# Large expert of a fused attention and mixture-of-experts kernel: blocks of 512 tokens in two parts of the middle width, and another order for the small experts' lanes

## The chip, the cores and the metric

One core of a Trainium2 chip. The metric is the device time of one execution in microseconds (us), as the median of the runs shown. Engines: PE is TensorE (its weight loads are listed apart as PEld), DVE is VectorE, ACT is ScalarE, POOL is GpSimd, SP is SyncE. All tensors are fp32. The matrix products run on the type fp32r, each as three passes over a rounded part and a rest (hi·hi, hi·lo, lo·hi).

## The reference

Masked attention over 4 x 8 heads of 576 tokens with head width 64, then a feed-forward with a SoLU and a layer norm (512 to 1024 to 512), then a mixture of eight experts with one expert per token:

```
x  = attention(q, k, v)                      # 2304 tokens x 512
h  = x @ w_in;  solu = h * softmax(h)
x2 = (layernorm(solu) * g_ln) @ w_out        # 2304 x 512
logits = x2 @ w_gate + modality_bias[modality_id]
e_idx  = argmax(logits);  gate = softmax(logits)[e_idx]
for e in range(8):                           # the experts
    mask = e_idx == e
    out[mask] = gate[mask] * (relu(x2[mask] @ w1[e]) @ w2[e])
```

Each w1[e] is 512 x 1024, each w2[e] is 1024 x 512.

## The kernel before

The program has three stages. Attention runs to about 130 us. The feed-forward loops over 18 tiles of 128 tokens to about 360 us; line 610 holds its matmuls, 512 columns wide, twelve to a half of the up product. The experts make up the rest, and the change lies there.

After four tiles the kernel chooses the expert with the most tokens so far, the large one ("lead"), and loads its weights. That expert is computed for every token, and only the rows that belong to it are scattered to the output. The other experts ("small") are computed on gathered tokens, in tiles that have two lanes of 64 tokens each; a lane works through its own list of experts (entries), and `starts` tells in which tile an entry begins.

The large expert works in 9 blocks of 256 tokens (`BLK`), block 0 inside the last two slots of the feed-forward loop. A block on PE is `lead_up` four times, then `lead_down` twice. `lead_up(o, n)` (line 993) makes two chunks of 128 of the middle width: two chains of 12 matmuls of 256 columns (line 1010) into the two halves of one PSUM bank, and there are two such banks (`lead_h_ps`). ACT takes each bank with a relu and rounds it (`lead_round_h`, line 1058), DVE makes the rest (`lead_rest_h`, line 1070); PE may overwrite a bank only when DVE is done with it (`lhl_ready`). `lead_down(o, tt)` (line 1014) gives 128 tokens of output from all eight chunks: 24 matmuls of 512 columns (line 1025) into `lead_y_ps[tt]`. ACT scales that with the gate (`lead_take_y`, line 1065) into one of two buffers `lead_y`, and POOL scatters it to HBM (`lead_scatter`, line 1081). DVE stages the block's row numbers first (`lead_stage_scatter`, line 1076), once the scatters of the block before have landed. The next block's x is rounded by ACT and its rest made by DVE (lines 1042 and 1048) after the last up of the block.

Beside blocks 1 and 2 DVE works out the routing of the small experts, each engine strictly in program order: `place` (from line 1364), counts and entries (lines 1496 to 1522), `place_tokens` (1377 to 1390), `build_slots(0)` (1403 to 1411), the metadata (1532 to 1557, ending in `meta_ready`, for which SP's loads of the small experts' weights wait), `build_slots(1)` and `(2)`. PE sums each of the three builds with six matmuls (`sum_slots`, line 1654): the first after block 2's ups, the second between its two `lead_down`, the third behind them. After blocks 3, 4 and 5 come the small experts' tiles (`run_tile`, lines 1689 to 1711; the first token tile is turned by `turn(0)` between block 5's ups and downs), then blocks 6, 7 and 8, and the end.

Of the kernel before, what the change touches and what calls it, by code (L numbers as in the profile page):

```python
# [20 lines left out]
def fused_kernel(nc, q, k, v, w_in, w_out, g_ln, modality, w_gate, modality_bias, w1, w2, out):  # L35
# [27 lines left out]
    with ctx:  # L63
# [19 lines left out]
        lnT_lo = sb("lnT_lo", FF, F32R)  # L83
        x_hi = sb("x_hi", 2 * DM, F32R)
        x_lo = sb("x_lo", 2 * DM, F32R)
        xT = sb("xT", KC * T)
# [80 lines left out]
        lead_sidx = sb("lead_sidx", 2, I32)  # L167
# [68 lines left out]
        htok_ps, hT_ps, xgT_ps, y_ps = pair0, pair1, bank[2], bank[3]  # L236
        lead_h_ps = [pair0[:, 0:HALF], pair0[:, HALF:2 * HALF]]
        lead_y_ps = [bank[0], bank[1]]
# [82 lines left out]
        lscattered = sem("lscattered")  # L321
# [360 lines left out]
        def solu_tile(dve, t):  # L682

            if inside(t, -1):
                rest_x(dve, t + 1)
            solu_scale(dve, t)
            if at(t, NT - 1):
                lead_rest_x(dve, 0, 0)
                lead_rest_x(dve, 0, 1)
            solu_stats(dve, t)  # L690
            solu_centre(dve, t)
# [240 lines left out]
        BLOCKS = T // BLK  # L932
        ENTRIES_AT = 6
# [59 lines left out]
        def lead_up(pe, o, n):  # L993

            if n == 0:
                pe.wait_ge(lxl_ready, 2 * o + 1)
                if static(o) and o == 0:
                    pe.wait_ge(lead_split, PIECES)
                    pe.wait_ge(solu_link, 5 * (NT - 1) + 3)
            wait(pe, lhl_ready, 4 * o + n - 1)  # L1000
            for jj in range(2):
                j = 2 * n + jj
                passes = 0
                for c in range(KC):
                    if j == 0 and c == KC // 2:
                        pe.wait_ge(lxl_ready, 2 * o + 2)
# [7 lines left out]
        def lead_down(pe, o, tt):  # L1014

            if static(o) and o == 0:
                pe.wait_ge(x2T_kept, NT)
            wait(pe, ly_out, 2 * o + tt - 1)
            for j in range(FC):
                if tt == 0 and j % 2 == 0:  # L1020
                    pe.wait_ge(lhl_ready, 4 * o + j // 2 + 1)
# [7 lines left out]
        def lead_x_cols(o, half):  # L1029

            src = xT[:, half * KC // 2 * T:(half + 1) * KC // 2 * T].rearrange("p (c n) -> p c n", c=KC // 2)
            return src[:, :, bass.ds(o * BLK, BLK)], slice(half * HALF, (half + 1) * HALF)

        def lead_round_x(act, o, half):
            if half == 0:
                act.wait_ge(x2T_kept, 2 * o + 2)
                if static(o) and o == 0:
                    act.wait_ge(h_ready, NT)
                else:
                    act.wait_ge(lhid_ready, 4 * o)  # L1040
            src, cols = lead_x_cols(o, half)
            act.copy(x_hi[:, cols].rearrange("p (c n) -> p c n", c=KC // 2), src).then_inc(lxh_ready, 1)

        def lead_rest_x(dve, o, half):
            dve.wait_ge(lxh_ready, 2 * o + half + 1)
            src, cols = lead_x_cols(o, half)
# [3 lines left out]

        def lead_round_h(act, o, n):
            act.wait_ge(lhid_ready, 4 * o + n + 1)
            if static(o) and o == 0:
# [4 lines left out]
            act.activation(lead_h_hi[n], lead_h_ps[n % 2], ACT.Relu).then_inc(lhh_ready, 1)  # L1058

        def lead_take_y(act, o, tt):  # L1060
            act.wait_ge(ly_ready, 2 * o + tt + 1)
            act.wait_ge(lsidx_ready, o + 1)
            if static(o) and o == 0:
                act.wait_ge(x2_stored, 16 * NT)
            act.activation(lead_y[tt], lead_y_ps[tt][:, :], ACT.Copy,  # L1065
                           scale=tok_pair[:, bass.ds(4 * o + 2 * tt + 1, 1)]).then_inc(ly_out, 1)

        def lead_rest_h(dve, o, n):
            dve.wait_ge(lhh_ready, 4 * o + n + 1)
            dve.scalar_tensor_tensor(out=lead_h_lo[n], in0=lead_h_ps[n % 2], scalar=0.0,  # L1070
                                     in1=lead_h_hi[n].bitcast(F32), op0=ALU.max, op1=ALU.subtract).then_inc(lhl_ready, 1)

        def lead_stage_scatter(dve, o):

            wait(dve, lscattered, 32 * o)
            dve.tensor_scalar(lead_sidx[:, :], lead_rows[:, bass.ds(2 * o, 2)], 0.0, None, ALU.add).then_inc(lsidx_ready, 1)

        def lead_scatter(pool, o, tt):
            pool.wait_ge(ly_out, 2 * o + tt + 1)
            pause(pool)  # L1080
            pool.indirect_dma_start(out=out, out_offset=bass.IndirectOffsetOnAxis(ap=lead_sidx[:, tt:tt + 1], axis=0),  # L1081
                                    in_=lead_y[tt], in_offset=None, bounds_check=T - 1, oob_is_err=False).then_inc(lscattered, 16)

        def lead_block_pe(pe, o):
            for n in range(4):
                lead_up(pe, o, n)
            lead_down(pe, o, 0)
            lead_down(pe, o, 1)

        def lead_block_act(act, o):  # L1090
            for n in range(4):
                lead_round_h(act, o, n)
            if not (static(o) and o == BLOCKS - 1):
                lead_round_x(act, o + 1, 0)
                lead_round_x(act, o + 1, 1)
            lead_take_y(act, o, 0)
            lead_take_y(act, o, 1)

        def lead_block_dve(dve, o):
            for n in range(4):  # L1100
                lead_rest_h(dve, o, n)
            lead_stage_scatter(dve, o)
            if not (static(o) and o == BLOCKS - 1):
                lead_rest_x(dve, o + 1, 0)
                lead_rest_x(dve, o + 1, 1)

        def lead_block_pool(pool, o):
            lead_scatter(pool, o, 0)
            lead_scatter(pool, o, 1)


        def solu_pe(pe):
# [55 lines left out]
            def ranks():  # L1168

                pe.wait_ge(hot_ready, 2)  # L1170
                pe.matmul(lgT_ps[:, 0:NE], before[:, :], hot[:, :], start=True, stop=True)
                pe.matmul(lgT_ps[:, NE:2 * NE], ones_bf[:, :], hot[:, :], start=True, stop=True,
                          skip_group_check=True).then_inc(rank_ready, 1)

            def slot(t):
                if at(t, NT):
                    lead_up(pe, 0, 0)
# [3 lines left out]
                    lead_up(pe, 0, 1)  # L1181
# [7 lines left out]
                if at(t, NT + 1):  # L1189
                    lead_up(pe, 0, 2)  # L1190
                    turn_logits(3)
                    turn_x2(t - 2)
                    lead_up(pe, 0, 3)
                    gate_logits(4)
                    lead_down(pe, 0, 0)
                    turn_logits(4)
                    lead_down(pe, 0, 1)
# [29 lines left out]
        def solu_act(act):  # L1227
# [34 lines left out]
            def slot(t):  # L1262
# [4 lines left out]
                if at(t, NT):  # L1267
                    lead_round_h(act, 0, 0)
                    take_logits(1)
                if at(t, NT + 1):  # L1270
                    take_logits(3)
                    lead_round_h(act, 0, 2)
# [9 lines left out]
                if at(t, NT - 1):  # L1282
                    lead_round_x(act, 0, 0)
                    lead_round_x(act, 0, 1)
                if at(t, NT):
                    lead_round_h(act, 0, 1)
                    take_logits(2)
                if at(t, NT + 1):
                    lead_round_h(act, 0, 3)
# [7 lines left out]
            lead_round_x(act, 1, 0)  # L1297
            lead_round_x(act, 1, 1)
            exp_gates(2, SNAP, NT)
            lead_take_y(act, 0, 0)  # L1300
            lead_take_y(act, 0, 1)
            lead_block_act(act, 1)


        def solu_dve(dve):
# [50 lines left out]
            def place():  # L1356
# [8 lines left out]
                step(dve.tensor_tensor_scan(run_n, not_first[:, :], lgT_ps[:, NE:2 * NE], 0.0, ALU.mult, ALU.add))  # L1365
                step(dve.tensor_tensor(rank_of, run_n, lgT_ps[:, NE:2 * NE], ALU.subtract))
                step(dve.tensor_tensor(rank_of, rank_of, lgT_ps[:, 0:NE], ALU.add))
# [48 lines left out]
            def take_slots():  # L1416
# [3 lines left out]
                dve.tensor_copy(slots[:, 0:n], lg_ps[:, 0:n])  # L1420
                link(dve.tensor_copy(slots[:, NS:NS + n], lg_ps[:, n:2 * n]), place_link, 15)
                link(dve.tensor_tensor(slots[:, NS:NS + n], slots[:, NS:NS + n], lg_ps[:, 2 * n:3 * n], ALU.add),
                     place_link, 16)

            def slot(t):
                if at(t, NT):
                    lead_rest_h(dve, 0, 0)
                if at(t, NT + 1):
                    lead_rest_h(dve, 0, 2)
# [8 lines left out]
                if at(t, NT):  # L1438
                    lead_rest_h(dve, 0, 1)
                    take_logits(1)  # L1440
                    take_logits(2)
                if at(t, NT + 1):
                    take_logits(3)
                    lead_rest_h(dve, 0, 3)
# [29 lines left out]
            def rows_of_lead():  # L1474
# [4 lines left out]
                dve.wait_ge(rows_link, 2)  # L1479

# [3 lines left out]
            lead_stage_scatter(dve, 0)  # L1484
            lead_rest_x(dve, 1, 0)
            lead_rest_x(dve, 1, 1)
            gates(2, SNAP, NT)
            for n in range(4):
                lead_rest_h(dve, 1, n)
            lead_stage_scatter(dve, 1)  # L1490
            lead_rest_x(dve, 2, 0)
            lead_rest_x(dve, 2, 1)
# [31 lines left out]
            lead_rest_h(dve, 2, 0)  # L1524
            place_tokens()
            lead_rest_h(dve, 2, 1)
            build_slots(0)
            lead_rest_h(dve, 2, 2)
            lead_rest_h(dve, 2, 3)
            lead_stage_scatter(dve, 2)  # L1530
# [31 lines left out]
            build_slots(1)  # L1562
            lead_rest_x(dve, 3, 0)
            lead_rest_x(dve, 3, 1)
            build_slots(2)
            take_slots()


        def solu_pool(pool):
# [38 lines left out]
            lead_block_pool(pool, 0)  # L1608
            lead_block_pool(pool, 1)
# [34 lines left out]
        def experts_pe(pe):  # L1644
# [3 lines left out]
            lead_block_pe(pe, 1)  # L1648
# [258 lines left out]
```

## Time and profile before

| what | us |
|---|---|
| median of 3 runs (lowest, highest) | 602.59 (602.17, 603.0) |
| span of the profiled execution | 600.1 |
| PE busy in it | 579.2 (97%) |
| DVE, ACT, POOL busy | 314.8, 226.3, 152.6 |

The median lies 2.5 us above the span of the profiled execution. Busy times of PE are not added up here: neighbouring matmuls overlap in the records (each lasts longer than the step from its start to the next start). The steps from start to start are what counts; the chain of waits prints them as stretches of so many matmuls.

### The profile page before, as it was taken

What the parts mean: (1) busy time and instruction counts of PE and PEld (TensorE: products, weight loads), DVE (VectorE), ACT (ScalarE), POOL (GpSimd) and SP (SyncE); (2) the same over time, 40 slices, a digit from 0 to 9 for tenths busy, and PEclk for the clock granted to TensorE, in tenths of its full rate; (3) what the DMA queues carried; (4) which work ended last, traced back from release to release, by engine and by line L of the source; (5) the groups of instructions that cost most, each with busy time, mean ns of one, the idle gap of its engine ahead of it and who ended that gap; (6) DMA issues with size and microseconds to landing.
All of it is one profiled execution on the core that took longest, in us unless ns stands there. A gap on an engine that the chain in (4) does not pass through costs nothing.

```text
span 600.1 us, 11053 instructions
## 1 busy us (share of the span) xinstructions
PE 579.2 (97%) x3555; PEld 475.8 (79%) x3556; DVE 314.8 (52%) x746; ACT 226.3 (38%) x709; POOL 152.6 (25%) x170
## 2 busy tenths in 40 slices
PE   5999999999999999999999999998999999999995
PEld 4777777768888788888888878987989974499894
DVE  5999999875666666665666623258212011130210
ACT  3788888743323333434343322212122221121120
POOL 5666666650101111234222300110000111101001
PEclk9999999999999999999999999999999999999999
DMA  9667777300000071000000000000960116300000
GB/s 178 155 165 171 176 173 192 80 21 19 17 17 36 17 276 41 18 23 29 17 17 17 35 2 18 33 35 1 368 244 17 49 36 215 128 8 34 15 17 35
DMA packets 68876, 47.22 MB, mean 79 GB/s; under 512 B 54744, under 2 KB 56760, under 8 KB 68848
## 3 DMA queue, kind: packets, MB, share of 16 engines
q1 hardware_dynamic: 64560, 40.49, 23.3%
q0 software_dynamic: 1920, 5.77, 2.6%
q10 hardware_dynamic: 2368, 0.59, 0.6%
q8 instruction: 17, 0.28, 0.2%
q14 instruction: 11, 0.09, 0.1%
HBM read 37.40 MB, written 9.96 MB: 79 GB/s over the span
## 4 chain that ended last, share of the span: by engine, by line
PE 91%; DVE 5%; issue 1%; DMA 1%; ACT 0%; POOL 0%; ACTq 0%; DVEq 0%; POOLq 0%
PE pair L1010 17%; PE bank L610 16%; PE pair L610 16%; PE bank L1025 16%; PE pair L743 5%; PE pair L771 3%; PE pair L1118 3%; PE pair L727 3%; PE pair L1711 2%; PE pair L1689 2%; PE pair L741 2%; PE bank L754 2%; PE bank L1138 1%; DVE arena L868 1%; DVE work L898 1%
## 5 line engine op out<-in xcount | busy, mean ns | idle before, releaser
L1010 PE MATMUL pair<-x_hi,lead_hi 128*128 128x256 f32 x288 | 82.1, 285 | 0.0
L1010 PE MATMUL pair<-x_lo,lead_hi 128*128 128x256 f32 x288 | 81.6, 283 | 0.0
L1010 PE MATMUL pair<-x_hi,lead_lo 128*128 128x256 f32 x288 | 81.6, 283 | 0.0
L1588 POOL TENSOR_TENSOR rstd<-ln_small 128x1 f32 (+1 forms) x18 | 25.4, 1411 | 169.3 <-DVE ln_small L678 169.3
L1081 POOL DMA_INDIRECT out<-work,lead_sidx x18 | 17.9, 992 | 187.6 <-ACT work L1065 156.4
L610 PE MATMUL pair<-w_hi,x_hi 128*128 128x512 f32 x144 | 58.7, 407 | 0.1
L610 PE MATMUL pair<-w_hi,x_lo 128*128 128x512 f32 x144 | 56.5, 393 | 0.0
L610 PE MATMUL bank<-w_hi,lnT_hi 128*128 128x512 f32 x144 | 56.3, 391 | 0.0
L1010 PEld LDWEIGHTS pair<-x_hi,lead_hi 128*128 128x128 f32 x288 | 55.3, 192 | 1.3 <-issue 0.8
L610 PE MATMUL pair<-w_lo,x_hi 128*128 128x512 f32 x144 | 56.2, 390 | 0.0
L610 PE MATMUL bank<-w_lo,lnT_hi 128*128 128x512 f32 x144 | 56.1, 390 | 0.0
L610 PE MATMUL bank<-w_hi,lnT_lo 128*128 128x512 f32 x144 | 56.1, 390 | 0.0
L1010 PEld LDWEIGHTS pair<-x_lo,lead_hi 128*128 128x128 f32 x288 | 55.3, 192 | 0.3
L1010 PEld LDWEIGHTS pair<-x_hi,lead_lo 128*128 128x128 f32 x288 | 55.3, 192 | 0.0
L1070 DVE SCALAR_TENSOR_TENSOR lead_h<-pair,lead_h 128x512 fp32r<-128x512 f32 x18 | 12.5, 692 | 77.4 <-ACT lead_h L1058 77.2
L1025 PE MATMUL bank<-lead_hi,lead_h 128*128 128x512 f32 x144 | 47.9, 394 | 0.0
L811 ACT ACTIVATE work<-pair,neg_max 96x128 f32<-96x128 f32 (+2 forms) x128 | 44.4, 363 | 4.3 <-DVE neg_max L877 3.3
L743 PE MATMUL pair<-arena 128*96 128x256 f32 (+2 forms) x176 | 45.8, 379 | 0.0
L1314 DVE TENSOR_TENSOR lnT_lo<-pair,lnT_hi 128x512 fp32r<-128x512 f32 x36 | 23.2, 686 | 40.8 <-ACT lnT_hi L1245 40.8
L868 DVE COPY arena<-pair 64x192 f32<-64x192 f32 (+2 forms) x142 | 40.3, 334 | 4.4 <-PE pair L727 3.7
L575 POOL TENSOR_TENSOR work<-work,row_stats 96x512 f32<-96x512 f32 (+2 forms) x32 | 32.0, 1001 | 38.8 <-DVE row_stats L890 38.8
L1065 ACT ACTIVATE work<-bank,tok_pair 128x512 f32<-128x512 f32 x18 | 12.4, 688 | 77.1 <-PE bank L1025 75.4
(239 smaller groups left out, 1211.7 us busy)
## 6 DMA issues: line engine op xcount, KB each, us to landing
entry<-in_moe_w SPq DMA_DIRECT2D x12, 1024.0 KB, 9.9
arena<-in_q SPq DMA_DIRECT2D x32, 144.0 KB, 2.8
x_dram<-work SPq DMA_DIRECT2D x18, 256.0 KB, 2.0
arena<-in_moe_w SPq DMA_DIRECT2D x8, 512.0 KB, 7.7
arena<-in_k SPq DMA_DIRECT2D x28, 144.0 KB, 3.1
arena<-in_v SPq DMA_DIRECT2D x16, 144.0 KB, 2.2
work<-in_v SPq DMA_DIRECT2D x16, 135.0 KB
arena<-in_moe_w_in SPq DMA_DIRECT2D x8, 256.0 KB, 3.2
```

The lines of the kernel that those rows point to most:

```text
L575: pool.tensor_tensor(block, block, row_inv[g % 3][0:rows, 0:n].unsqueeze(2).to_broadcast([rows, n, keys]), ALU.mult).then_inc(normed, 1)
L610: ins = pe.matmul(ps[:, cols], a, b, start=first and n == 1, stop=last and n == 3 * len(lhs))
L727: ins = pe.transpose(ps[:, j * JR:(j + 1) * JR], tokens, ident[0:JR, 0:JR])
L743: ins = pe.matmul(score_ps[g % 2][0:rows, n * 2 * keys:(n + 1) * 2 * keys], q_cols(local, t), k_cols(local, t), start=False, stop=(t == ti ...
L771: ins = pe.matmul(o_ps[g % 2][hh * D:(hh + 1) * D, n * rows:(n + 1) * rows], v_tile(local, t, hh), probs_T[g % 2][0:keys, at_:at_ + rows], ...
L811: ins = act.activation(probs[g % 3][0:rows, cols], score_ps[g % 2][0:rows, cols], ACT.Exp, bias=neg_max[g % 2][0:rows, n:n + 1], accum_out ...
L868: ins = dve.tensor_copy(dst, src)
L1010: ins = pe.matmul(lead_h_ps[n % 2][:, jj * BLK:(jj + 1) * BLK], a[:, w], b[:, x], start=(passes == 1), stop=(passes == 3 * KC))
L1025: ins = pe.matmul(lead_y_ps[tt][:, :], a, b[:, w], start=(j == 0 and n == 0), stop=(j == FC - 1 and n == 2))
L1118: ins = pe.transpose(lnT_ps[:, c * P:(c + 1) * P], first_or(t, solu0, solu)[:, c * P:(c + 1) * P], ident[:, :])
L1314: dve.tensor_tensor(lnT_lo[:, cols], lnT_ps[:, cols], lnT_hi[:, cols].bitcast(F32), ALU.subtract).then_inc(lnl_ready, 1)
L1588: pool.tensor_tensor(rstd[:, bass.ds(t, 1)], var_eps, minus_half, ALU.pow).then_inc(rstd_ready, 1)
```

## The change

The large expert's block 0 stays as it is (256 tokens). The remaining 2048 tokens become four blocks of 512 tokens (`BIG`, o = 0 to 3). An up product is now one chain of 12 matmuls of 512 columns for one chunk of the middle width (`big_up`). The middle width is done in two halves: four ups, then the downs of these four chunks for all four token parts, then the same with the other four chunks. So four outputs (`lead_y_ps`, four PSUM banks) stay open over the block. The rounded x lies where `x_hi` and `x_lo` lay together (`big_x`), the rest of x is written over x itself (`xT_rest`, the same memory as `xT`).

With it moves: the gathered tokens' and the small experts' output banks, the banks of the ranks and the slot sums; the row numbers of all 18 token tiles are staged once, so ACT and no longer DVE waits for a scatter to land before its buffer is reused, one semaphore for each of the two buffers. `sum_slots` stands in block 0 (twice, amid the second half's downs) and in block 1 (once, behind the first half's ups). DVE's order is place, entries, `place_tokens`, `build_slots(0)`, the rest of block 0, `build_slots(1)`, metadata, `build_slots(2)`. The small experts' tiles come after block 2, with `turn(0)` ahead of the last 12 matmuls of it, and one block follows. `starts` is no longer a running sum in each lane: an entry begins no sooner than the other lane's entry ahead of it.

```diff
+        BIG = HALF
+        BIGS = (T - BLK) // BIG
+        BIG_T = BIG // P
+        ENTRIES_AT = 3
...
+            wait(act, lscattered[tile % 2], 16 * (tile // 2))
+            act.activation(lead_y[tile % 2], lead_y_ps[tt][:, :], ACT.Copy,
+                           scale=tok_pair[:, 2 * tile + 1:2 * tile + 2]).then_inc(ly_out, 1)
...
+        def big_rest_x(dve, o, c):
+            dve.wait_ge(lxh_ready, 2 + KC * o + c + 1)
+            src, hi = big_x_cols(o, c)
+            dve.tensor_tensor(xT_rest[:, src], xT[:, src], hi.bitcast(F32), ALU.subtract).then_inc(lxl_ready, 1)
...
+        def big_up(pe, o, j):
+            pe.wait_ge(lhl_ready, relu_rows(o, j) - 1)
+            passes = 0
+            for c in range(KC):
+                if j == 0:
+                    pe.wait_ge(lxl_ready, 2 + KC * o + c + 1)
+                w = slice(c * F + j * P, c * F + (j + 1) * P)
+                src, hi = big_x_cols(o, c)
+                for a, b in ((lead_hi, hi), (lead_hi, xT_rest[:, src]), (lead_lo, hi)):
+                    passes += 1
+                    ins = pe.matmul(lead_h_ps[j % 2], a[:, w], b, start=(passes == 1), stop=(passes == 3 * KC))
+            ins.then_inc(lhid_ready, 1)
+
+        def big_down(pe, o, tt, rows):
+            for j in rows:
+                if tt == 0:
+                    pe.wait_ge(lhl_ready, relu_rows(o, j) + 1)
+                if j == 0:
+                    pe.wait_ge(ly_out, min(2, tt + 1) if o == 0 else 2 + BIG_T * (o - 1) + tt + 1)
+                hi, lo = (x[j % 4][:, tt * P:(tt + 1) * P] for x in (lead_h_hi, lead_h_lo))
+                w = slice(KC * F + j * DM, KC * F + (j + 1) * DM)
+                for n, (a, b) in enumerate(((hi, lead_hi), (hi, lead_lo), (lo, lead_hi))):
+                    ins = pe.matmul(lead_y_ps[tt][:, :], a, b[:, w],
+                                    start=(j == 0 and n == 0), stop=(j == FC - 1 and n == 2))
+            if rows[-1] == FC - 1:
+                ins.then_inc(ly_ready, 1)
...
+        def big_first_downs(pe, o, half):
+            for rows in (range(4 * half, 4 * half + 3), range(4 * half + 3, 4 * half + 4)):
+                for tt in range(2):
+                    big_down(pe, o, tt, rows)
+
+        def big_last_down(pe, o, half, tt):
+            big_down(pe, o, tt, range(4 * half, 4 * half + 4))
...
+        def big_block_act(act, o):
+            for n in range(FC):
                 lead_round_h(act, o, n)
+            if o < BIGS - 1:
+                for c in range(KC):
+                    big_round_x(act, o + 1, c)
+            for tt in range(BIG_T):
+                lead_take_y(act, o, tt)
...
-            for lane in range(2):
-                cols = slice(lane * LANE_E, (lane + 1) * LANE_E)
-                order(dve.tensor_tensor_scan(incl[:, cols], ones8[:, cols], ent_tiles[:, cols], 0.0, ALU.mult, ALU.add))
-            order(dve.tensor_tensor(starts, incl, ent_tiles, ALU.subtract))
+            one = lambda x, n: x[:, n:n + 1]
+            order(dve.memset(starts, 0.0))
+            order(dve.tensor_copy(one(starts, 1), one(ent_tiles, 0)))
+            order(dve.tensor_tensor(one(starts, LANE_E + 1), one(ent_tiles, LANE_E), one(starts, 1), ALU.max))
+            for p in range(2, LANE_E):
+                for mine, other in ((p, LANE_E + p - 1), (LANE_E + p, p)):
+                    order(dve.scalar_tensor_tensor(out=one(starts, mine), in0=one(starts, mine - 1), scalar=one(ent_tiles, mine - 1),
+                                                   in1=one(starts, other), op0=ALU.add, op1=ALU.max))
+            order(dve.tensor_tensor(incl, starts, ent_tiles, ALU.add))
...
+            big_ups(pe, 0, 0)
+            big_downs(pe, 0, 0)
+            big_ups(pe, 0, 1)
+            big_first_downs(pe, 0, 1)
             sum_slots(0)
+            big_last_down(pe, 0, 1, 2)
+            big_last_down(pe, 0, 1, 3)
             sum_slots(1)
+            big_ups(pe, 1, 0)
             sum_slots(2)
+            big_downs(pe, 1, 0)
+            big_ups(pe, 1, 1)
+            big_downs(pe, 1, 1)
...
+            big_ups(pe, last, 1)
             pe.wait_ge(meta_ready, 1)
+            big_first_downs(pe, last, 1)
+            big_last_down(pe, last, 1, 2)
+            pe.wait_ge(ly_out, 2 + BIG_T * last + 1)
             turn(0)
+            big_last_down(pe, last, 1, 3)
```

## Rows read from the trace of the kernel before

**Rows 1.** The page: span; shares of the chain that ended last, by engine and line.

```profile
span 600.1 us, 11053 instructions
...
PE 91%; DVE 5%; issue 1%; DMA 1%; ACT 0%; POOL 0%; ACTq 0%; DVEq 0%; POOLq 0%
PE pair L1010 17%; PE bank L610 16%; PE pair L610 16%; PE bank L1025 16%; PE pair L743 5%; PE pair L771 3%; PE pair L1118 3%; PE pair L727 3%; PE pair L1711 2%; PE pair L1689 2%; PE pair L741 2%; PE bank L754 2%; PE bank L1138 1%; DVE arena L868 1%; DVE work L898 1%
```

**Rows 2.** Chain in order of time, matmuls: start us, length us, engine, line, count.

```profile
292.31 2.73 PE pair L610 x12
...
376.96 11.57 PE pair L1010 x96
388.53 10.91 PE bank L1025 x48
```

**Rows 3.** The granted clock (PEclk), 525.51 to 593.24 us: window, length, busy by engine.

```profile
525.51:593.24 67.73, 67.69 (x433) 61.49 (x432) 12.10 (x23) 12.66 (x22) 5.86 (x6) 1.00 0.05 20
```

**Rows 4.** PE's timeline at the second slot sum: start, length, line, [idle <- releaser].

```profile
416.73 0.39 PE L1025 MATMUL bank<-lead_hi,lnT_lo 128*128 128x512 f32 x1
418.95 0.88 PE L1654 MATMUL pair<-slot_col,slot_lo 128*128 128x120 f32 x6 [1.82 <-DVE slot_col L1411]
```

**Rows 5.** Chain in order of time, from the third slot sum to PE's end.

```profile
425.37 0.61 PE pair L1654 x6
...
470.89 11.51 PE pair L1010 x96
482.84 10.91 PE bank L1025 x48
493.75 7.02 PE pair L1689 x32
...
509.70 6.87 PE pair L1689 x32
...
525.51 11.94 PE pair L1010 x96
...
582.29 10.92 PE bank L1025 x48
```

**Rows 6.** Timelines of ACT and DVE: one drain of an up bank (of 36).

```profile
431.84 0.60 ACT L1058 ACTIVATE lead_h<-pair 128x512 fp32r<-128x512 f32 x1 [2.28 <-PE pair L1010]
432.47 0.69 DVE L1070 SCALAR_TENSOR_TENSOR lead_h<-pair,lead_h 128x512 fp32r<-128x512 f32 x1 [2.19 <-ACT lead_h L1058]
```

**Rows 7.** Timelines of ACT and DVE: x of the next block, 256 tokens.

```profile
389.06 1.13 ACT L1042 CAST x_hi<-xT 128x512 fp32r<-128x512 f32 x2
389.87 1.29 DVE L1048 TENSOR_TENSOR x_lo<-xT,x_hi 128x512 fp32r<-128x512 f32 x2
```

**Rows 8.** DVE's timeline: the routing, first and last operation of its pieces.

```profile
391.07 0.23 DVE L1364 TENSOR_SCALAR not_first<-not_first 128x144 f32<-128x144 f32 x1
...
396.59 0.17 DVE L1522 SCALAR_TENSOR_TENSOR first_slot<-ld,first_slot 128x8 f32<-128x8 f32 x1
403.05 0.69 DVE L1070 SCALAR_TENSOR_TENSOR lead_h<-pair,lead_h 128x512 fp32r<-128x512 f32 x1 [6.29 <-ACT lead_h L1058]
...
407.02 0.95 DVE L1403 TENSOR_TENSOR slot_lo<-iota_row,tok_f 128x768 fp32r<-128x768 f32 x1
...
412.29 0.17 DVE L1532 TENSOR_SCALAR ld<-ld 128x8 f32<-128x8 f32 x1
...
416.29 0.95 DVE L1403 TENSOR_TENSOR slot_lo<-iota_row,tok_f 128x768 fp32r<-128x768 f32 x1
```

**Rows 9.** Chain in order of time: the two steps behind PE's end.

```profile
593.24 0.70 ACT work L1065
594.80 0.97 POOL out L1081
```

**Rows 10.** The scatters of line 1081, us from the issue's start to landing.

```profile
DMA to landing us min/median/max: 2.6/2.7/6.7
```

**Rows 11.** The page's DMA issues: loads of the small experts' weights.

```profile
entry<-in_moe_w SPq DMA_DIRECT2D x12, 1024.0 KB, 9.9
```

More of the change, by code:

```diff
@@ L83, in fused_kernel @@
         lnT_lo = sb("lnT_lo", FF, F32R)
+        with nc.sbuf_tensor("big_x", [P, 4 * DM], F32R) as big_x:
+            pass
         x_hi = sb("x_hi", 2 * DM, F32R)
         x_lo = sb("x_lo", 2 * DM, F32R)
+        with nc.sbuf_tensor("xT_rest", [P, KC * T], F32R) as xT_rest:
+            pass
         xT = sb("xT", KC * T)
@@ L320, in fused_kernel @@
         ly_out = sem("ly_out")
-        lscattered = sem("lscattered")
+        lscattered = [sem(f"lscattered{n}") for n in range(2)]
         w1_in = [[sem(f"w1_in{b}_{part}") for part in range(2)] for b in range(2)]
@@ new lines, in big_ups, with big_downs @@
+        def big_ups(pe, o, half):
+            for j in range(4 * half, 4 * half + 4):
+                big_up(pe, o, j)
+        def big_first_downs(pe, o, half):
[4 more added lines that the diff above has]
+            big_down(pe, o, tt, range(4 * half, 4 * half + 4))
+        def big_downs(pe, o, half):
+            big_first_downs(pe, o, half)
+            for tt in range(2, BIG_T):
+                big_last_down(pe, o, half, tt)
@@ new lines, in big_block_pe, with big_block_dve @@
+        def big_block_pe(pe, o):
+            for half in range(2):
+                big_ups(pe, o, half)
+                big_downs(pe, o, half)
+        def big_block_act(act, o):
+            for n in range(FC):
+                lead_round_h(act, o, n)
+            if o < BIGS - 1:
[3 more added lines that the diff above has]
+                lead_take_y(act, o, tt)
+        def big_block_dve(dve, o):
+            for n in range(FC):
+                lead_rest_h(dve, o, n)
+            if o < BIGS - 1:
+                for c in range(KC):
+                    big_rest_x(dve, o + 1, c)
@@ L1112, in solu_pe, with big_block_pool @@
+        def big_block_pool(pool, o):
+            for tt in range(BIG_T):
+                lead_scatter(pool, o, tt)
         def solu_pe(pe):
@@ L1296, in solu_act @@
             slots_of(act, slot)
-            lead_round_x(act, 1, 0)
-            lead_round_x(act, 1, 1)
+            for c in range(KC):
+                big_round_x(act, 0, c)
             exp_gates(2, SNAP, NT)
-            lead_take_y(act, 0, 0)
-            lead_take_y(act, 0, 1)
-            lead_block_act(act, 1)
+            lead_take_y(act, None, 0)
+            lead_take_y(act, None, 1)
+            big_block_act(act, 0)
         def solu_dve(dve):
@@ L1751, in relu @@
                 act.activation(h_tok[:, cols], htok_ps[:, cols], ACT.Relu).then_inc(hid_out, 1)
-            for n in range(4):
-                lead_round_h(act, ENTRIES_AT - 1, n)
-            lead_round_x(act, ENTRIES_AT, 0)
-            lead_round_x(act, ENTRIES_AT, 1)
+            last = ENTRIES_AT - 1
+            for n in range(FC):
+                lead_round_h(act, last, n)
+            for c in range(KC):
+                big_round_x(act, ENTRIES_AT, c)
+            lead_take_y(act, last, 0)
+            lead_take_y(act, last, 1)
             take_x(0)
-            lead_take_y(act, ENTRIES_AT - 1, 0)
-            lead_take_y(act, ENTRIES_AT - 1, 1)
+            lead_take_y(act, last, 2)
+            lead_take_y(act, last, 3)
             with act.Fori(0, tiles_total(act)) as s:
@@ L1763, in experts_act @@
                 take_x(s + 1)
-            with act.Fori(ENTRIES_AT, BLOCKS - 1) as o:
-                lead_block_act(act, o)
-            lead_block_act(act, BLOCKS - 1)
+            for o in range(ENTRIES_AT, BIGS):
+                big_block_act(act, o)
         def experts_dve(dve):
-            with dve.Fori(3, ENTRIES_AT - 1) as o:
-                lead_block_dve(dve, o)
+            for n in range(4, FC):
+                lead_rest_h(dve, 1, n)
+            for c in range(KC):
+                big_rest_x(dve, 2, c)
             def ids(s):
@@ L1811, in experts_dve @@
                 stage_scatter(s + 1)
[L1813 to L1815 removed]
+            for o in range(ENTRIES_AT, BIGS):
+                big_block_dve(dve, o)
         def experts_pool(pool):
[L1818 to L1819 removed]
+            big_block_pool(pool, 1)
             def gather(s):
```

250 lines of the change are left out of this document (111 added, 139 removed).

## The prediction

> **What bounds the kernel now.** I read the shares of the chain that ended last first: 91% of it is PE, and the large expert's two matmul lines hold a third of the span, L1010 (ups) 17% and L1025 (downs) 16% [rows 1]. So time is gained only where PE's stretches get shorter or its holes close. Then the chain in order of time, for the step of one matmul. 96 matmuls of 256 columns take 11.57 and 11.51 us, 0.120 each [rows 2, 5]; 48 of 512 columns take 10.91 us, 0.227 each [rows 2]. Twice the columns cost 1.89 times as much: about 13 ns of every matmul do not depend on its width. The granted clock is 1.00 over the last three blocks, the upper of its two levels (2.4 GHz) [rows 3]. Last PE's timeline, for its holes: from block 1 to the end I find one, at the second slot sum. The last down matmul starts at 416.73, the next would follow 0.23 us later, and PE waits for DVE's `slot_col` until 418.95 [rows 4]. The drain of an up bank, 0.60 us on ACT and 0.69 on DVE, fits into the 2.88 us that PE fills the other bank [rows 6].
>
> **The ups.** Nothing changes before 376.96 but the banks of the ranks, so the sum starts there. Block 0 keeps its form. Eight blocks of 256 become four of 512: 768 matmuls of 256 columns become 384 of 512, the same columns, half as many instructions and weight loads. A new up is a chain of 12 matmuls of 512 columns into one bank; the feed-forward has that very shape, 2.73 us [rows 2]. Four blocks of eight ups are 32 x 2.73 = 87.4 us, against 8 x 11.51 = 92.1: 4.7 gained. Bounds: 0.227 x 12 = 2.72 (0.3 us better in sum), and twice the narrow step, 2.88 (no gain); I take 2.73, from the same shape.
>
> Here the Trainium skill speaks against the change ("TensorE: Matmul & The Clock Gate", section "Wait — 56ns, not 53.3ns?"): it gives the fixed part of a warm matmul as about 2.5 ns. By that 384 fewer matmuls would give back only 1.0 us, an estimate from that page, and the time below would be 3.7 us higher. The rows have both widths in this kernel, and they show 13 ns.
>
> **The downs** keep number and width: 8 x 10.91 = 87.3 us [rows 2]. Only the order differs: two parts of a half run rows 0 to 2 first, so that the fourth chunk has 18 x 0.227 = 4.1 us for a drain of 0.60 + 0.69 us plus the hand-overs, some 1.4 us [rows 6]. Up j still waits for the drain of up j-2, and has 2.73 us for it.
>
> **The slot sums.** A sum that finds its builds ready costs 0.61 us [rows 5]; the second of before cost 2.0 us of waiting and 0.88 instead of 0.61, so 2.25 can be gained [rows 4]. Is DVE in time in the new order? The fourth drain of block 0 ends near 389.2. From there: place and entries, 391.07 to 396.76, 5.7 us; five operations more for the lanes' step, at the 5.7/23 = 0.25 us that one takes there, 1.2 us; `place_tokens`, at most 407.02 - 403.66 less a drain of 0.61, 2.7 us; a build, 416.29 to 418.95, 2.7 us [rows 4, 8]. DVE is through near 401.5. Queued behind are the drains of block 0's second half: PE needs the first of them before up 6, at 404.2, so it may begin at 403.5; 2 us to spare. PE asks for the first sum only at 415.2. After it (415.8) DVE makes `build_slots(1)`, done at 418.5; PE asks at 421.2, since 24 down matmuls stand between. The metadata follow (412.29 to 416.29, 4.0 us [rows 8]) and end near 422.5, then two drains of block 1 and `build_slots(2)`, done at 431.3; PE asks at 432.8. The smallest margin is 1.4 us, and I take no wait: three sums, 1.8 us.
>
> `meta_ready` comes 6 us later than before, and behind it SP's loads for the small experts: eight of the twelve [rows 11] can start at once. Their first user, the first tile, moves from 493.75 [rows 5] to about 510, so this cost is covered by 80 us of large blocks.
>
> **The edits at nothing.** Rounding x and its rest: four pieces of 0.57 and of 0.65 us [rows 7], 2.3 and 2.6 us, start behind the eighth up and hide under 10.9 us of downs. For the first new block ACT can begin when block 0's last up ends, and the first piece is due at 376.96 as now. Writing the rest over x is the same operation. The nine staging operations of DVE become one.
>
> **The new wait of ACT.** ACT waits for a scatter before it reuses one of two buffers, four times a block, and behind it stand the other `lead_take_y` and the next block's drains, for which PE waits at that block's third up. Let E be the end of a block on PE. The four outputs are ready at E-6.1, E-5.5, E-2.7 and E. From ACT's start to POOL's issue are 1.56 us [rows 9], from there to landing 2.7 [rows 10]. So the first lands at E-1.9 and the second, behind it on ACT and POOL, at E-0.6. The third goes 0.9 us later than it could, the fourth at E as soon as it is ready. PE needs ACT for the next block's first drain at E+2.7. No cost, and the end is as late behind PE as now.
>
> **The small experts' tiles.** Lines 1689 to 1711 are unchanged, 493.75 to 525.51: two passes, 31.8 us, and 0.4 us on leaving the loop (11.94 against 11.51) [rows 5]. `turn(0)` costs 0.44 (482.84 less 470.89 + 11.51). Its new wait, for the first output of block 2, is met 3 us earlier, with 12 matmuls queued behind it. On POOL the second gather now stands behind two scatters; the pass needs it 7 us after it begins. The new `starts` could lengthen the walk; twelve loads are three entries of four parts [rows 11], two passes [rows 5] mean one entry alone in a lane, of at most two tiles, and two of one tile in the other. With these the new rule begins every entry where the old one did.
>
> **The sum.** From 376.96: ups 87.4 + downs 87.3 + sums 1.8 + turn 0.4 + tiles 31.8 + leaving 0.4 = 209.1; PE ends at 586.1. Before it ended at 582.29 + 10.92 = 593.2 [rows 5]; the same terms there are 92.1 + 87.3 + 4.1 + 0.4 + 31.8 + 0.4 = 216.1 of 216.25, so the count is complete. Gain 7.15: 4.7 from the width, 2.25 from the hole, 0.2 unassigned. Span 600.1 - 7.15 = 592.95; the median lies 2.5 above the span; 595.4.
>
> **Rivals.**
> *DVE stays late.* Routing still shares DVE with the drains; should the chain run 2 us longer than summed, PE waits at a sum or a drain as it does now. For it: this is today's one hole. Against: margins of 1.4 to 14 us. Price as now, 2.2 us: 597.6.
> *The width gives less.* Should a wide up matmul in this place cost two narrow ones, 0.240 us, nothing of the 4.7 comes: 600.1. Against: the feed-forward's 2.73 for twelve [rows 2]. By the Trainium skill's 2.5 ns ("TensorE: Matmul & The Clock Gate", section named above) the time would be 599.1, an estimate from that page; both widths in the rows speak against it.
> *Scatters block ACT (slower).* With a landing of L us after the issue the fourth output starts at E-3.3+L, and PE is held in the next block once that passes E+3.4, so from L = 6.7 on. The slowest landing is 6.7, others 2.7 [rows 10]. The loss is (L-6.7) at each of the two passages between neighbouring new blocks and (L-3.3) at the end; slower than before from L = 8.4; at 9 us 10.3 lost: 605.7. Against: the blocks' ends lie away from the loads.
> *A third tile pass (slower).* If an entry begins later by the new rule, a pass of 15.9 us (509.70 - 493.75 [rows 5]) is added: 611.3. The counts above exclude it.
>
> **How the numbers follow.** Forecast 595.4: 0.82. DVE late: 0.09. Less from the width: 0.04. Scatters: 0.03. Third pass: 0.02. The range takes the forecast with its bounds (0.3 us better up rate, 0.5 us either way for the tiles, whose waits I did not resolve) down to 594.6, and DVE late up to 598.0. A difference under 0.2% (1.2 us) can't be told from no change. Faster: 0.82 + 0.09 + most of 0.04 = 0.94; same 0.02, for several small losses together; slower 0.04, the last two.
>
> **What would show it.** In the changed kernel: 12 up matmuls in 2.73 us; no PE hole over 0.5 us at line 1654's sums; all builds done before PE comes; the first tile pass near 510; PE's end near 586 with 6.9 us behind it; L1689 in two passes. Wrong are the ups if 12 take over 2.8 us; wrong is the cover if PE waits for DVE's up drains, or if ACT's third and fourth output of a block start more than 3 us after PE's end.

## The result and the profile after

| | before | after |
|---|---|---|
| median | 602.41 (602.17 to 603.0) | 594.74 (594.51 to 594.89) |
| ratio | | 0.987 [0.9858, 0.9882] |
| span of the profiled execution | 600.1 | 593.1 |
| matmuls of PE | 3555 | 3171 |
| first up behind block 0 (us) | 376.96 | 376.59 |
| ACT takes the last output (us) | 593.24 | 585.88 |
| the stretch between these two | 216.28 | 209.29 |

The prediction had 595.4, with 594.6 to 598.0 around it. The last row is the one to compare kernels by. I call it the expert stretch: it holds all that the change touches, and its start leaves out the attention stage, whose length differs by up to 0.9 us between executions.

First the shares of the chain, as in [rows 1] (columns: engine, tile, line, share). Line 1108 is the wide up, 1003 block 0's narrow one, 1121 the down, 1017 block 0's down.

```profile
span 593.1 us, 10093 instructions
...
PE 91%; DVE 5%; DMA 2%; issue 1%; POOL 0%; ACT 0%; ACTq 0%; POOLq 0%; DVEq 0%
PE bank L601 17%; PE pair L601 16%; PE pair L1108 14%; PE bank L1121 7%; PE pair L1121 6%; PE pair L734 5%; PE pair L762 3%; PE pair L1178 3%; PE pair L718 3%; PE bank L1778 2%; PE pair L1756 2%; PE pair L732 2%; PE bank L745 2%; PE pair L1003 2%; PE bank L1017 2%; PE bank L1198 1%
```

PE holds 91% as before; it was and is the bound. The chain in order of time shows where it got shorter (start us, length us, what).

```profile
376.59 10.97 PE pair L1108 x48
387.56 5.44 PE bank L1121 x24
393.00 5.44 PE pair L1121 x24
398.44 10.88 PE pair L1108 x48
409.32 5.44 PE bank L1121 x24
414.76 0.61 PE pair L1717 x6
415.38 5.56 PE pair L1121 x24
420.94 0.61 PE pair L1717 x6
421.55 11.00 PE pair L1108 x48
432.55 0.61 PE pair L1717 x6
...
509.94 7.02 PE pair L1756 x32
...
525.90 6.87 PE pair L1756 x32
...
534.62 7.10 PE bank L1778 x32
...
546.71 0.70 DVE lead_h L1056
547.45 5.75 PE pair L1108 x24
```

48 matmuls of the wide ups take 10.88 us, 2.72 for the twelve of one up, 0.2267 each: the feed-forward's step of [rows 2], and 21.76 us a block where the two narrow blocks took 2 x 11.51 [rows 5]. The three slot sums cost 0.61 us each and PE waits at none; the hole of [rows 4] is gone. Two tile passes of the same length as in [rows 5] begin 16 us later. The last two rows were not foreseen: behind the tiles the chain leaves PE, a drain on DVE starts only at 546.71, and PE goes on at 547.45. That is a small hole: from the tiles' end at 541.72 to 553.21 these 48 up matmuls take 11.49 us in place of 10.88.

### The profile page after: what moved, and what is told of

Its sections match the earlier page's. It is cut to its first block, busy times and chain, and to the rows that moved or that the text cites. A ratio compares the mean times of both kernels' runs of the same rounds, so it can differ in the third digit from the quotient of the medians.

```text
span 593.1 us, 10093 instructions
## 1 busy us (share of the span) xinstructions
PE 573.8 (97%) x3171; PEld 455.4 (77%) x3172; DVE 315.4 (53%) x743; ACT 227.2 (38%) x709; POOL 153.7 (26%) x170
## 4 chain that ended last, share of the span: by engine, by line
PE 91%; DVE 5%; DMA 2%; issue 1%; POOL 0%; ACT 0%; ACTq 0%; POOLq 0%; DVEq 0%
PE bank L601 17%; PE pair L601 16%; PE pair L1108 14%; PE bank L1121 7%; PE pair L1121 6%; PE pair L734 5%; PE pair L762 3%; PE pair L1178 3%; PE pair L718 3%; PE bank L1778 2%; PE pair L1756 2%; PE pair L732 2%; PE bank L745 2%; PE pair L1003 2%; PE bank L1017 2%; PE bank L1198 1%
## 5 line engine op out<-in xcount | busy, mean ns | idle before, releaser
L1056 DVE SCALAR_TENSOR_TENSOR lead_h<-pair,lead_h 128x512 fp32r<-128x512 f32 x18 | 12.5, 692 | 73.3 <-ACT lead_h L1052 73.3
L1108 PE MATMUL pair<-big_x,lead_hi 128*128 128x512 f32 x128 | 50.2, 392 | 0.1
L1108 PE MATMUL pair<-big_x,lead_lo 128*128 128x512 f32 x128 | 49.8, 389 | 0.0
L1108 PE MATMUL pair<-xT_rest,lead_hi 128*128 128x512 f32 x128 | 49.8, 389 | 0.0
L1052 ACT ACTIVATE lead_h<-pair 128x512 fp32r<-128x512 f32 x18 | 10.8, 600 | 91.8 <-PE pair L1108 87.4
L734 PEld LDWEIGHTS pair<-arena 128*96 128x96 f32 (+2 forms) x176 | 30.2, 175 | 5.7
L868 DVE TENSOR_REDUCE neg_max<-pair 96x4 f32<-96x512 f32 (+3 forms) x48 | 29.5, 615 | 7.9 <-PE pair L734 7.6
L718 PE MATMUL pair<-ident,arena 96*128 96x96 f32 x188 | 24.8, 258 | 8.2 <-DMA arena<-in_k 5.9
L601 PEld LDWEIGHTS bank<-w_hi,lnT_hi 128*128 128x128 f32 x144 | 27.0, 188 | 7.2 <-issue 1.7
```

Of the source, the lines that this page charges most:

```text
L601: ins = pe.matmul(ps[:, cols], a, b, start=first and n == 1, stop=last and n == 3 * len(lhs))
L718: ins = pe.transpose(ps[:, j * JR:(j + 1) * JR], tokens, ident[0:JR, 0:JR])
L734: ins = pe.matmul(score_ps[g % 2][0:rows, n * 2 * keys:(n + 1) * 2 * keys], q_cols(local, t), k_cols(local, t), start=False, stop=(t == ti ...
L868: dve.tensor_reduce(neg_max[g % 2][0:rows, 0:n], score_ps[g % 2][0:rows, 0:n * keys].rearrange("p (n c) -> p n c", n=n), AX.X, ALU.max, ne ...
L1108: ins = pe.matmul(lead_h_ps[j % 2], a[:, w], b, start=(passes == 1), stop=(passes == 3 * KC))
```

## The experiments

One number per kernel carries the comparison, the expert stretch of its profiled execution. Where the clock does not fall, repeats of one kernel agree within 0.03 us:

| kernel | stretch | what it is |
|---|---|---|
| before (four profiles) | 216.25 to 216.28 | |
| e2_sums | 214.16 | before, slot sums asked for later |
| e1_narrow | 214.08 | after, narrow ups |
| after, a0_again | 209.29, 209.32 | |
| e3_scan | 209.27 | after, old lane starts |
| e4_dve_late | 211.55 | after, 3.5 us more on DVE |
| e5_exit | 208.91 | after, no wait behind the tiles |
| e6_four_y | 209.29 | after, four output buffers |
| e7_both | 208.90 | e5 and e6 |
| e8_two_sums and its repeats e8_look3, e8_look1, e8_look2 | 212.14; 212.11, 213.71, 214.89 | after, two sums in a row |

**The width alone, undone** (e1_narrow):

```diff
-                    ins = pe.matmul(lead_h_ps[j % 2], a[:, w], b, start=(passes == 1), stop=(passes == 3 * KC))
+            for jj in range(2):
+                part = slice(jj * BLK, (jj + 1) * BLK)
...
+                        ins = pe.matmul(lead_h_ps[j % 2][:, part], a[:, w], b[:, part],
+                                        start=(passes == 1), stop=(passes == 3 * KC))
```

> The changed kernel with one thing undone: each up of a 512-token block is made of two chains of 12 matmuls of 256 columns in place of one chain of 512. Order, waits and everything else stay. Theory (the width is worth some 13 ns a matmul, and that is most of the gain): an up takes 24 x 0.120 = 2.88 us instead of 2.72, 32 ups cost 5.1 us more, time 594.7 + 5.1 = 599.8, and the slot sums still find their builds ready. Rival (the gain comes from the order of the work, the width only changes how the same columns are counted): under 1.5 us more, below 596.3.

Measured 599.46 (599.33 to 599.63), ratio 0.9947 [0.993, 0.9964]. The chain of it: 96 narrow up matmuls in place of 48 wide ones, 11.51 to 11.58 us in place of 10.88 to 11.00.

```profile
398.74 11.51 PE pair L1110 x96
410.26 5.47 PE bank L1124 x24
415.72 0.61 PE pair L1720 x6
```

The stretch is 4.79 us longer. 384 matmuls more for the same columns: 12.5 ns each. In a block away from the tiles it is 0.63 us for 48, or 13.1 ns (11.51 against 10.88); the ups behind the tiles lose less here than in the changed kernel (11.78 us, 0.27 over the step, against 0.61). Each matmul saved takes its weight load with it, and no run tells the two apart. So the width is worth 4.8 us, and the rival that the order makes the gain falls.

**The hole alone, closed in the kernel before** (e2_sums):

```diff
             sum_slots(0)
             lead_down(pe, 2, 0)
+            lead_down(pe, 2, 1)
             sum_slots(1)
-            lead_down(pe, 2, 1)
+            lead_up(pe, 3, 0)
             sum_slots(2)
-            with pe.Fori(3, ENTRIES_AT - 1) as o:
+            for n in range(1, 4):
+                lead_up(pe, 3, n)
+            lead_down(pe, 3, 0)
+            lead_down(pe, 3, 1)
+            for o in range(4, ENTRIES_AT - 1):
                 lead_block_pe(pe, o)
```

> The kernel before with one thing changed: PE's second slot sum stands behind block 2's second down, the third behind the first up of block 3, which is written out for it. Width and blocks stay as before. Theory (the hole at line 1654 was worth 2.25 us and closes when PE asks later): 602.4 - 2.2 = 600.2, no wait of PE at line 1654. Rival (DVE is the true limit there and PE meets it at the next drain): the wait turns up at an up of block 3 and the time stays within 0.5 us of 602.4.

Measured 599.64 (599.14 to 599.95), ratio 0.9947 [0.9931, 0.9964]. In its chain the sums cost 0.61 and 0.64 us, without a wait.

```profile
422.35 0.61 PE pair L1654 x6
422.96 2.94 PE pair L1010 x24
425.90 0.64 PE pair L1654 x6
```

The stretch falls by 2.12 us, and lands where e1_narrow lands (214.16 and 214.08): two ways to the same kernel, narrow and without the hole. The rival falls. But the median fell by 3.4 us, from 603.06, more than the stretch can tell; that is taken up below.

**The lanes' step, undone** (e3_scan): the eight small operations give way to the two running sums and the subtraction of before.

> The changed kernel with the old starts of the lanes: two running sums and a subtraction in place of eight small operations. Theory (these operations lie beside PE's work with 2 us to spare, and no entry moves): DVE is done with its first build about 1.1 us sooner, time unchanged, 594.7 within 0.4; two tile passes as before. Rival (the lanes' step is part of the gain or costs some of it): a change of more than 0.6 us either way.

Measured 595.11 (594.86 to 595.38); the stretch is 209.27 against 209.29, with two tile passes again. DVE's timeline of the changed kernel has the price: lines 1572 to 1579 run from 393.02 to 394.72, 1.7 us, where the old form takes 0.6, and nobody waits for it.

**DVE later** (e4_dve_late): eight comparisons, whose result nobody uses, ahead of the third build.

> The changed kernel with eight operations of 128x240 added on DVE ahead of its third build, about 8 x 0.44 = 3.5 us. In the changed kernel that build is done at 430.99 us and PE asks for it at 432.55, 1.55 us later. Theory (that margin is what covers DVE, and beyond it each us is one of PE's): PE waits 3.5 - 1.55 = 1.9 us at its third slot sum, with a slower restart 2.2 us, time 596.9. Rival (PE or the drains have more slack, or less): no change, or the full 3.5 us, 598.2.

Measured 597.15 median (596.91 to 599.33), ratio 0.992 [0.9897, 0.9943]. The rows are PE's wait and the piece of the chain around it:

```profile
PE pair L1722 <- DVE slot_col L1472: 2.0, 1, 2.0
```

```profile
427.55 0.69 DVE lead_h L1057
...
431.69 0.96 DVE slot_lo L1464
...
434.35 0.88 PE pair L1722 x6
```

2.0 us of waiting and a restart of 0.88 in place of 0.61: the stretch grows by 2.26 us, where 2.2 were expected from a margin of 1.55. The margin at the third build is a real one: it is what hides DVE, and it is thin.

**The wait behind the tiles, taken away** (e5_exit), beside the changed kernel on the same chip (a0_again). The staging of each pass's results is moved ahead of the drain into its own pass, so that no staging is left over when DVE leaves the loop; DVE's first pass is written out for that, and its loop begins at the second:

```diff
             stage_gather(1)
-            stage_scatter(0)
-            with dve.Fori(0, tiles_total(dve)) as s:
+            def run_tile(s):
                 take_hidden(s, 0)
                 take_hidden(s, 1)
                 stage_gather(s + 2)
+                stage_scatter(s)
                 take_y(s)
-                stage_scatter(s + 1)
+
+            run_tile(0)
+            with dve.Fori(1, tiles_total(dve)) as s:
+                run_tile(s)
```

> The changed kernel as it is, again, beside the three variants below on one chip. Expected 594.7 us, 7.7 less than before. If the 0.6 us by which its time fell more than its profiled span (7.7 against 7.0 us) belong to the one profiled execution of before, the difference of the times stays 7.7 here; if they are scatter of the median, it is nearer to 7.0.

> The changed kernel with DVE's staging of a small experts' scatter moved from the end of the pass before to the pass itself, ahead of its y. So DVE no longer waits for the last scatter's landing before it drains the last block's first up. Theory (that wait makes the hole of PE at 547.2 us, 0.24 us and a slower restart of 0.11): 0.3 to 0.4 us less, 594.35, and the drain of the first up starts at its ACT half's end, near 545.3 instead of 546.71. Rival (the hole is only moved to the next drain): no change.

a0_again 594.59 (594.39 to 595.4): 8.2 us under the kernel before beside it, whose seven executions there were all of the longer kind described below. e5_exit 594.03 (593.88 to 594.24), ratio to before 0.9852 [0.9835, 0.9868]. In DVE's timeline of the changed kernel the first drain of the last block stands behind a staging that waits for a landing; in e5_exit it follows ACT, and its chain has the same 48 up matmuls in 11.12 us. First the changed kernel, then e5_exit (timeline and chain), last the kernel before at the same place.

```profile
546.21 0.15 DVE L1859 COPY s_gate<-slots 128x1 f32 x1 [3.65 <-DMA out<-xT,s_idx]
...
546.71 0.69 DVE L1056 SCALAR_TENSOR_TENSOR lead_h<-pair,lead_h 128x512 fp32r<-128x512 f32 x1
```

```profile
544.98 0.69 DVE L1056 SCALAR_TENSOR_TENSOR lead_h<-pair,lead_h 128x512 fp32r<-128x512 f32 x1 [2.77 <-ACT lead_h L1052]
```

```profile
541.35 11.12 PE pair L1108 x48
```

```profile
530.02 0.15 DVE L1785 COPY s_gate<-slots 128x1 f32 x1 [3.65 <-DMA out<-xT,s_idx]
```

The stretch is 0.38 us shorter, so the rival falls; e7_both, with the same edit, has it again (208.90). The medians alone do not show it: e5_exit lies 0.56 us under a0_again, but e7_both (594.62) lies level with it. The kernel before had the same wait of DVE, 3.65 us for a landing, and 11.94 us in place of 11.51 for its ups behind the tiles [rows 5]. The prediction's 0.4 for leaving the loop had it inside, unrecognised; in the changed kernel the same place costs 0.61, and 0.24 of that stay in e5_exit.

**Four output buffers** (e6_four_y, from the second wide block on, the later two in memory that the layer norm no longer needs) and **both edits** (e7_both):

> The changed kernel with four buffers for the scaled output from the second 512-token block on, where it has two: ACT then never waits for a scatter to land. Theory (ACT's wait for a landing, 9.9 us in four blocks, delays only third outputs that nobody waits for): the third output of a block starts 0.9 us sooner, time unchanged within 0.2 us. Rival (the wait costs something, at the passages or at the end, where the stretch behind PE's end was 7.24 us in place of 6.89): 0.3 us or more less.

> The two edits together: staging moved, four output buffers. If they are independent, the time is the sum of both gains: 594.35 where the buffers give nothing, 594.0 where they give 0.35.

e6_four_y 594.91 (594.63 to 595.37), e7_both 594.62 (594.18 to 595.02). ACT's timelines of the changed kernel and of e6_four_y at the end of the second wide block show that the wait is gone: the third output starts 87.62 us after the first up (464.21, after 3.00 us of waiting for the DMA), with four buffers 86.65 us after it (463.75, released by PE), 0.97 us sooner.

```profile
464.21 0.69 ACT L1067 ACTIVATE work<-pair,tok_pair 128x512 f32<-128x512 f32 x1 [3.00 <-DMA out<-work,lead_sidx]
465.96 0.69 ACT L1067 ACTIVATE work<-pair,tok_pair 128x512 f32<-128x512 f32 x1 [1.06 <-PE pair L1121]
```

```profile
463.75 0.69 ACT L1069 ACTIVATE g_row<-pair,tok_pair 128x512 f32<-128x512 f32 x1 [2.03 <-PE pair L1123]
466.48 0.69 ACT L1069 ACTIVATE g_row<-pair,tok_pair 128x512 f32<-128x512 f32 x1 [2.03 <-PE pair L1123]
```

The stretch stays at 209.29, and at 208.90 with e5's edit. ACT's new wait costs nothing. The medians of e6 and e7 are 0.3 and 0.6 us above their partners a0 and e5, while their stretches are equal. Behind PE's end all four take 7.2 us in their profiled executions, and e7's first wide up starts at 376.90 where e5's starts at 376.24: that difference lies ahead of the stretch, in the attention stage. What moves that stage from one execution to the next stays open.

**Why the median fell by more than the span.** The executions of the kernel before, listed with their mean granted clock, fall into two groups: 20 of 26 at 0.993 to 0.994 with spans of 600.6 to 601.4 us, 6 at 0.996 to 0.999 with 599.8 to 600.2. The profiled one of the prediction (0.999, 600.1) was of the second, shorter kind. All 32 executions of the eight kernels in which PE does not wait at a slot sum (after, a0, e1, e2, e3, e5, e6, e7) show 0.996 to 0.998.

> The kernel before, unchanged, profiled again. Its profiled execution of the prediction had a mean granted clock of 0.999 and a span of 600.1 us, while seven later executions had 0.993 to 0.994 and 600.7 to 601.3. Theory (PE's wait of 2 us at line 1654 lets the clock fall for a while in most executions): a stretch at the lower level shortly behind 418 us, with matmuls of 512 columns at twice their step, and the stretch from 376.96 to PE's end 0.6 us or more longer than 216.3. Rival (the low clock lies behind PE's end only, and the spans differ by the start of attention): the stretch is 216.3 again.

> The changed kernel with the second slot sum directly behind the first, so that PE must wait for DVE's second build as the kernel before did, in the new blocks. In the changed kernel that build takes DVE from 415.42 to 418.04 us. If only the wait counts: 2.7 us and a slower restart of 0.3, time 597.6 and the clock of all executions as in the changed kernel, 0.996 to 0.998. If such a wait also lets the clock fall in most executions: clock near 0.993 and 0.5 to 2.5 us more, 598.1 to 600.1.

The three further profiled executions of the kernel before (b0_look1, b0_look2, b0_look3; 601.96, 602.2 and 601.97 us) were of the shorter kind again, clock 0.996, with stretches of 216.25 to 216.28; they decide nothing about the longer kind. e8_two_sums gave 599.89 median over 597.32 to 601.41: three executions at 0.996 with spans of 595.6 to 595.7, one at 0.994 with 597.2, four at 0.991 with 599.0 to 599.6. The three short ones, 597.3 to 597.5 us, are what the wait alone was to make (597.6); the four long ones, 600.8 to 601.4, lose even more than the other case foresaw. Three further executions of it were profiled:

> The changed kernel with the two slot sums in a row, profiled again to catch one of its long executions (mean granted clock 0.991, span 599.0 to 599.6, against 0.996 and 595.6). If the clock falls at PE's wait: a stretch at the lower level behind 418 us, matmuls of 512 columns at about 0.43 us a step there, some 3.4 us lost by its end, and the time ahead of 415 and behind it as in the short ones. If not: the 3.4 us lie elsewhere.

They were of all three kinds: e8_look3 596.0 us span, e8_look1 597.1, e8_look2 598.9. The windows of e8_look2, then of e8_look1 and e8_look3 (columns: window, length, busy us and instructions of PE, PEld, DVE, ACT, POOL, granted clock, DMA share, GB/s):

```profile
400.00:414.00 14.00, 14.00 (x63) 11.60 (x62) 6.32 (x11) 4.46 (x8) 0.00 (x0) 1.00 0.00 1
414.00:418.00 4.00, 1.53 (x11) 1.24 (x9) 2.33 (x5) 1.37 (x2) 1.85 (x2) 0.92 0.02 7
418.00:420.00 2.00, 1.77 (x7) 1.77 (x8) 1.69 (x11) 0.00 (x0) 0.65 (x1) 0.50 0.67 243
420.00:422.00 2.00, 2.00 (x6) 1.52 (x6) 1.82 (x9) 0.00 (x0) 0.00 (x0) 0.50 0.03 8
422.00:424.00 2.00, 2.00 (x7) 1.52 (x6) 0.17 (x1) 0.00 (x0) 0.00 (x0) 0.50 0.00 0
424.00:426.00 2.00, 2.00 (x10) 1.65 (x9) 0.00 (x0) 0.69 (x1) 0.00 (x0) 0.96 0.00 0
```

```profile
418.00:419.00 1.00, 1.00 (x8) 0.92 (x8) 0.83 (x7) 0.00 (x0) 0.08 (x1) 1.00 0.52 170
...
420.00:422.00 2.00, 2.00 (x6) 1.55 (x5) 1.46 (x5) 0.00 (x0) 0.00 (x0) 0.50 0.03 8
...
423.00:424.00 1.00, 1.00 (x6) 0.83 (x5) 0.00 (x0) 0.55 (x1) 0.00 (x0) 1.00 0.00 0
```

```profile
418.00:424.00 6.00, 5.84 (x29) 4.93 (x30) 3.62 (x20) 0.69 (x1) 1.10 (x2) 1.00 0.22 79
```

and PE's timeline in e8_look2:

```profile
418.23 1.54 PE L1717 MATMUL pair<-slot_col,slot_lo 128*128 128x120 f32 x6 [2.69 <-DVE slot_col L1471]
...
422.24 0.63 PE L1121 MATMUL pair<-lead_hi,lnT_hi 128*128 128x512 f32 x1
422.67 0.63 PE L1121 MATMUL pair<-lead_lo,lnT_hi 128*128 128x512 f32 x1
```

PE waits 2.69 us. From the end of the wait to past 424 us the granted clock is 0.50, the lower level of 1.2 GHz, and matmuls of 512 columns start 0.43 us apart in place of 0.227. That costs 2.8 us on top of the wait (stretch 214.89 against 212.11 in e8_look3, where PE waits as long and the clock stays at 1.00). In e8_look1 PE goes on at 417.65 at the full clock, the low stretch comes later and is shorter, and it costs 1.6. So a wait of PE has two prices: its length, in every execution, and a fall of the clock near its end or soon after, in some.

For the kernel before itself, with its wait of 2.0 us, this is concluded and not seen: its longer executions have the lower mean clock and 0.9 us more of span on average, e2_sums, in which little but that wait changes, has no such execution in four, and e4_dve_late, with a wait of the same 2.0 us, has one in four (0.993, span 597.6 against 595.1). It fits that e2_sums lies 2.4 us under the nine shorter executions of the kernel before (602.0 us on average), near its 2.12 of stretch, where the median had 3.4. But all four profiled executions of the kernel before are of the shorter kind, so no trace shows where a longer one loses its time.

## Why the prediction was right in its mechanism, and what was mis-sized

- **Ups, 4.7 us.** Right. 48 wide up matmuls in 10.88 us make 87.0 us for four blocks, where the sum had 87.4; undoing the width alone costs 4.79. By the fixed 2.5 ns that the Trainium skill gives in "TensorE: Matmul & The Clock Gate", section "Wait — 56ns, not 53.3ns?", that would have been 1.0, an estimate from that page; e1_narrow's 12.5 ns a matmul, with a weight load to each, decides for the rows.
- **The hole, 2.25 us.** Right in place: 2.12 by e2_sums. Too small for the medians if, as concluded above, the wait has a second price in most executions of the kernel before; the profiled execution did not show one.
- **Margins on DVE.** Predicted: first build done at 401.5, second at 418.5, third at 431.3, PE asking at 415.2, 421.2 and 432.8. Measured in the changed kernel: 401.1, 418.0 and 431.0, PE asking at 414.8, 420.9 and 432.6. e4_dve_late confirms the last margin by using it up.
- **Edits at nothing.** Right: ACT's wait (e6_four_y), the lanes' step (e3_scan), the later `meta_ready` (the first tile follows the downs without a gap at 509.94). Third output at E-1.8 as summed (584.10, PE's end near 585.88), the fourth at E.
- **Tiles.** Two passes, first at 509.94 ("near 510"). The 0.4 us on leaving the loop was taken as fixed and has become 0.61; most of it is DVE's wait for a landing, and e5_exit gets 0.38 back.
- **The sum.** 209.1 predicted for PE from its first new up, 209.3 measured. Span 592.95 predicted, 593.1 measured; that this is so near is partly luck. The stretch is 0.16 us longer than summed and the end behind it 0.36 longer, while in this execution the first new up happened to start 0.37 earlier (376.59); in a0_again it starts at 377.11, and the span is 593.6.
- **From span to median: the step that failed.** I added 2.5 us, the difference between the median of before and the span of one profiled execution. That mixed a constant with a difference between executions, and carried both over to the new kernel. Time less span of one and the same execution is 1.8 us in all four executions of the changed kernel (594.89 and 593.1 in the profiled one); in 29 executions of the kernel before it is 1.7 to 2.2, 2.0 on average. With 1.8 the sum gives 594.75, against 594.74 measured. So 0.2 us of the 2.5 is a difference of that constant between the kernels; e2_sums has 2.0 still and e1_narrow 1.7, so it goes with the new blocks, and no run shows what makes it. The other 0.5 is that the median of before (602.59) lies between its shorter executions (602.0 on average) and its longer ones, and the changed kernel has none of the longer kind. The three runs behind that median have no clock on record and are placed by their times. So the gain was 7.7 us (8.2 beside a0_again, 602.8 to 594.59), where the sum had 7.15.
- **Rivals.** DVE late, scatters and a third pass did not come. The first was near: e4_dve_late meets it with 3.5 us more on DVE. The second was not: the slowest landing in the changed kernel took 3.6 us, where the prediction had a loss begin at 6.7. For the third, both rules for the starts give two passes (e3_scan).

Behind PE's end the changed kernel takes 7.22 us, before it took 6.86, and e6_four_y with four buffers 7.2; e1_narrow has 7.2 and e2_sums 6.8. The 0.36 us go with the new blocks and not with the buffers or the width; what makes them stays open.

## What to carry to other kernels

When PE is the bound, count its matmuls as a fixed part and a part by columns, from two widths in the same trace; widening the moving operand to a full bank then has a worth that can be read off, here 12.5 ns for each matmul saved, with its weight load. Ask for the result of a side engine as late as the order allows, and write down the margin: a wait of PE costs its length and, in some executions, a slower stretch behind it. Before adding a constant from span to median, take it from one execution, see by its clock whether the profiled one is typical, and do not expect the constant to be the same in another kernel.

## What the runs showed of the hardware

A wait of 2.7 us in an otherwise busy PE was followed by a granted clock of 0.50 in five of eight executions of e8_two_sums by their mean clock, and in two of its three repeats by the trace; it cost 1.6 and 2.8 us in those two. I had priced such a wait at its length and 0.27 us for the restart. At a granted clock of 1.00 a matmul of 512 columns took 226.7 ns (the changed kernel) and one of 256 columns 119.9 ns (the kernel before and e1_narrow), each with its own weight load, so that some 13 ns of each do not depend on the width.
